# Low parts of a times b computed by VectorE in every token tile, in a fused linear-attention and feed-forward kernel

### What does this kernel compute?

```python
for t in range(S):                      # B, H, S, D = 4, 8, 768, 48
    cur = u * outer(k[t], v[t])
    y[t] = r[t] @ (state + cur)
    state = w[t][:, None] * state + outer(k[t], v[t])
x = y.transpose(0, 2, 1, 3).reshape(3072, 384)
a, b = x @ w1, x @ w2                   # 384 -> 1024
x = ((a * b) @ w3) @ w_out              # 1024 -> 1024 -> 384
h = x @ w_in                            # 384 -> 2048
out = (h * clip(h + 3, 0, 6) / 6) @ w_out2
```

### Which lines change?

The low part `abl` is taken by VectorE in tiles 0 to 4 as well, in the slot after the one that made `ab`, behind that slot's attention work. All waits for GpSimd's count of low parts become waits for VectorE's.

```diff
                 if i == 0:
-                    pe.wait_ge(*((dve_lo, f + 1) if m == LAST else (pool_lo, KF * m + f + 1)))
+                    pe.wait_ge(dve_lo, KF * m + f + 1)
...
             e.wait_ge(act_hi, KF * m + f)
-            e.wait_ge(*((dve_lo, f) if m == LAST and f else (pool_lo, KF * m + f)))
+            e.wait_ge(dve_lo, KF * m + f)
...
-    def pool_ab_lo(e, m, f):
+    def dve_ab_lo(e, m, f):
+
         e.wait_ge(act_hi, KF * m + f + 1)
         at = (KF * m + f) % BUFS
-        nc.gpsimd.tensor_tensor(abl[:, at, :], ab[:], abh[:, at, :].bitcast(FP32), ALU.subtract).then_inc(pool_lo, 1)
-
-    def dve_ab_lo(e, f):
-
-        e.wait_ge(act_hi, KF * LAST + f + 1)
-        at = (KF * LAST + f) % BUFS
         nc.vector.tensor_tensor(abl[:, at, :], ab[:], abh[:, at, :].bitcast(FP32), ALU.subtract).then_inc(dve_lo, 1)
...
             for slot in range(SLOTS):
                 dve_round(dve, ln, n, n % NG, slot, n // NG % 2)
+                for m, f in ends(*slot_before(n, slot), "b") if n >= NG else []:
+                    dve_ab_lo(dve, m, f)
                 for part in w12_parts(n, slot):
                     dve_w12_lo(dve, part)
...
+        for m, f in ends(ROUNDS - 1, SLOTS - 1, "b"):
+            dve_ab_lo(dve, m, f)
         for f in range(KF):
             dve_ab_mult(dve, LAST, f)
-            dve_ab_lo(dve, f)
+            dve_ab_lo(dve, LAST, f)
...
             for slot in range(SLOTS):
-                for m, f in ends(*slot_before(n, slot), "b") if n >= NG else []:
-                    pool_ab_lo(pool, m, f)
                 pool_round(pool, lp, n, n % NG, slot)
-        for m, f in ends(ROUNDS - 1, SLOTS - 1, "b"):
-            pool_ab_lo(pool, m, f)
```

More of the change, by code:

```diff
@@ L250, in program @@
     pool_link = sem("pool_link")
-    pool_ruk, pool_lo, pool_dec = (
-        sem("pool_" + x) for x in ("ruk", "lo", "dec"))
+    pool_ruk, pool_dec = (sem("pool_" + x) for x in ("ruk", "dec"))
     HEAD = ((0, D), (HALF, HALF + D))
```

### What did one profiled run look like?

One profiled execution on the slowest core, in us unless ns is written; L12 is line 12 of the kernel. 1 busy time (PEld: TensorE's weight loads), 2 busy tenths in 40 slices (PEclk: granted clock), 3 DMA queues, 4 the chain that ended last, 5 costly groups with the idle time before them and its releaser, 6 DMA issues.

```text
span 852.2 us, 19091 instructions
## 1 busy us (share of the span) xinstructions
PE 839.2 (98%) x8235; PEld 670.2 (79%) x8235; DVE 498.5 (58%) x633; ACT 343.5 (40%) x678; POOL 111.5 (13%) x86
## 2 busy tenths in 40 slices
PE   9989999999999999999999999999999999999998
PEld 5556778778778777788888888888888888888886
DVE  7868879789798888881354533433433433433332
ACT  2546454453552452552344433333323333333222
POOL 1110323423413323321000000000000000000000
PEclk9989999999999999999999999999999999999999
DMA  9934315045034043103002001001001001000001
GB/s 330 344 80 118 73 49 120 27 94 118 25 98 97 26 118 83 39 27 148 39 1 111 1 1 38 1 0 38 1 1 37 1 1 37 0 0 37 0 0 38
DMA packets 12270, 51.02 MB, mean 60 GB/s; under 512 B 1856, under 2 KB 1984, under 8 KB 10464
## 3 DMA queue, kind: packets, MB, share of 16 engines
q1 hardware_dynamic: 11904, 48.83, 19.7%
q10 hardware_dynamic: 288, 1.05, 0.3%
HBM read 45.16 MB, written 4.72 MB: 59 GB/s over the span
## 4 chain that ended last, share of the span: by engine, by line
PE 83%; DVE 12%; issue 2%; DMA 1%; ACT 1%; DVEq 0%; ACTq 0%
PE bank L948 23%; PE bank L734 19%; PE bank L970 11%; PE bank L747 9%; PE HB L970 8%; DVE X L538 5%; PE PT L970 4%; PE HB L310 2%; PE HB L331 2%; PE bank L821 1%; DVE T L542 1%; DVE XR L622 1%; DMA X<-in_rkT 1%; PE HB L320 1%; PE HB L365 1%
## 5 line engine op out<-in xcount | busy, mean ns | idle before, releaser
L1151 DVE SCALAR_TENSOR_TENSOR graw<-gt,bank 128x512 f32<-128x512 f32 x95 | 65.3, 688 | 169.3 <-ACT gt L1058 169.3
L1058 ACT ACTIVATE gt<-bank 128x512 f32<-128x512 f32 x95 | 56.8, 598 | 179.3 <-PE bank L948 179.3
L734 PE MATMUL bank<-xh,w12h 128*128 128x512 f32 x288 | 114.8, 399 | 0.3 <-DVE ab L774 0.3
L734 PE MATMUL bank<-xh,w12l 128*128 128x512 f32 x288 | 114.3, 397 | 0.0
L734 PE MATMUL bank<-xl,w12h 128*128 128x512 f32 x288 | 113.8, 395 | 0.0
L948 PE MATMUL bank<-zh,wih 128*128 128x512 f32 x288 | 112.0, 389 | 0.0
L948 PE MATMUL bank<-zl,wih 128*128 128x512 f32 x288 | 112.0, 389 | 0.0
L948 PE MATMUL bank<-zh,wil 128*128 128x512 f32 x288 | 112.0, 389 | 0.0
L1153 DVE TENSOR_TENSOR gl<-graw,gh 128x512 fp32r<-128x512 f32 x95 | 65.8, 692 | 66.4 <-ACT gh L1062 66.4
L1062 ACT ACTIVATE gh<-graw 128x512 fp32r<-128x512 f32 x95 | 60.0, 632 | 72.0 <-DVE graw L1151 72.0
L538 DVE TENSOR_TENSOR X<-X,T 128x1024 f32<-128x1024 f32 x60 | 83.6, 1394 | 2.9 <-ACT XR L432 0.5
(11 more groups left out here) (139 smaller groups left out, 1476.5 us busy)
## 6 DMA issues: line engine op xcount, KB each, us to landing
nrk<-in_rk SPq DMA_DIRECT2D x11, 768.0 KB, 7.5
X<-in_rkT SPq DMA_DIRECT2D x20, 384.0 KB, 7.2
nv<-in_vp SPq DMA_DIRECT2D x12, 512.0 KB, 4.1
out_y<-osb SPq DMA_DIRECT2D x18, 256.0 KB, 2.1
W<-in_wT SPq DMA_DIRECT2D x22, 192.0 KB, 3.5
w<-in_w3T SPq DMA_DIRECT2D x8, 512.0 KB, 9.4
w12raw<-in_w SPq DMA_DIRECT2D x3, 1024.0 KB, 14.8
wiraw<-in_w_in SPq DMA_DIRECT2D x1, 3072.0 KB, 11.0
```

The costliest lines, as they stand in the source:

```text
L734: last = nc.tensor.matmul((pa if kind == "a" else pb)[:, :], lhs, (xh, xl, xh)[part][par][:, kk, :], start=(i == 0), stop=(i == UP // 2 - 1))
L1058: nc.scalar.activation(gt[:], hb[f % 2][:, :], ACT.Relu, bias=3.0).then_inc(act_t, 1)
L1151: nc.vector.scalar_tensor_tensor(graw[:], gt[:], 6.0, hb[f % 2][:, :], ALU.min, ALU.mult).then_inc(dve_g, 1)
```

### How long did it take before?

| | |
|---|---|
| time, median of 3 (lowest to highest) | 852.73 us (852.4 to 853.07) |
| the profiled execution: time, span | 853.95 us, 852.2 us |
| granted TensorE clock, mean | 0.995 |
| busy: TensorE, VectorE, ScalarE, GpSimd | 839.2 (98%), 498.5 (58%), 343.5 (40%), 111.5 us (13%) |
| 80 to 400 us, rows of 40 us: TensorE, VectorE | 39.5 to 40.0, 23.2 to 36.0 us |
| low parts by GpSimd (L785): count, median, longest | 40, 1298 ns, 2141 ns, from 87.6 to 402.4 us |
| GpSimd idle before them, until ScalarE's high part | 210.4 us |

### Did it help?

New time over old: 0.9975, so close to no change.

The changed kernel takes 851.34 us (median of 20 runs, 849.18 to 852.37); the kernel before, run beside it, took 853.12 us (20 runs, 851.78 to 856.17). The ratio is 0.9975, 95% interval 0.9967 to 0.9983: a gain of 0.25%, or 2.1 us (the medians lie 1.78 us apart).

The account below looks back on a forecast made before the run. The prediction took TensorE to set the pace, with VectorE right behind. A gain up to 1.5 us, a loss of about 1 us and perhaps another 0.5 in the first tile nearly cancel: 853.0 us, range 851.2 to 856.0.

Parts of the forecast that it names:

- The collision of the two engines: VectorE beside GpSimd's subtraction: product of pairs 1.67 instead of 0.69 us, three updates 4.71 instead of 3.69, about 1.0 us lost each.
- TensorE as the limit: Where the change acts, TensorE sets the pace; from 80 to 400 us it waits only 2.5 us for VectorE.
- The first costs 0.69: Critical stretch: the first added subtraction costs 0.69 us, saving 0.98 in an even round and nothing in an odd one.
- The last one: Third added subtraction of an even round's critical stretch: costs 0.69 us and saves 1.02.
- the middle one: Second added subtraction of an even round's stretch: lands in a 1.08 us wait and shows as about 0.3 us.
- The slack takes about 0.5: Odd rounds: of a net +0.7 us on VectorE, its slack before TensorE waits absorbs about 0.5 us.
- Up to 1.5 us: Gain on TensorE from some five even rounds, each with a net -0.3 us on VectorE's critical stretch.
- Perhaps another 0.5: First tile, where VectorE also splits w12: a further loss of perhaps 0.5 us.
- The strongest way to a slower end: Odd-round slack under half a microsecond, or later products delaying TensorE's next column block: 0.7 us or more in ten rounds, 860 us.

### Why was the prediction wrong?

**The outcome.** The forecast was 853.0 us and most likely no change, with a chance of 0.17 for a gain of more than 0.2%. The measured gain is 2.1 us (ratio 0.9975, interval 0.9967 to 0.9983), with 851.34 us just inside the range of 851.2 to 856.0. The collision of the two engines was seen; the sizes of the terms were wrong. The forecast added a gain of 1.5 us in even rounds, a loss of about 1 us in odd rounds and one of 0.5 us in the first tile, so nothing in sum. Measured were a gain of 1.37 us behind the first tile, with no loss of the odd rounds left over in it, and a gain of 0.58 us in the first tile, 1.95 us in sum. The two losses that did not come are the miss.

**The main cause.** GpSimd's subtraction held up VectorE's instructions that read two operands from SBUF, on a stretch for whose end TensorE waited. This critical stretch runs from the middle state to the half-scores `XR` on VectorE. The three updates of X took 4.71 us beside it and take 3.74 us without it. With a spare subtraction on GpSimd in the same places, and all real ones on VectorE, the updates took 4.71 us again and the kernel 863.68 us. With only blocks 3 and 7 of each tile moved, those beside the updates, two rounds took 65.17 us, as with all 40 moved (65.18; before 65.62).

**TensorE as the limit: right.** Added work on VectorE costs nothing while it stays within TensorE's time, and a shorter VectorE brings back only what TensorE waited for. With no low part at all the critical stretch was 1.2 us shorter than in the changed kernel, and two rounds still took 65.18 us.

**"The first costs 0.69": too much.** This is the main step that failed. The forecast charged the first and the last of the three added subtractions with a duration of 0.69 us. Put between two instructions of which the second waits for the first, it costs less: before, the left-over state `dec` and the product of pairs `T<-W` start 0.72 us apart where no subtraction of GpSimd holds them up; with a low part between them they start 1.21 us apart (222.03 and 223.24 us). The cost is 0.49 us. Two rows of before, the second for what follows:

```profile
257.48 0.69 DVE L578 TENSOR_TENSOR dec<-mid,T 128x512 f32<-128x512 f32 x1
258.20 0.69 DVE L542 TENSOR_TENSOR T<-W 128x512 f32<-128x512 f32 x1
...
277.77 1.22 DVE L661 TENSOR_TENSOR XR<-X,rec 128x1024 f32<-128x1024 f32 x1
```

The last one, ahead of the half-scores, changed the distance from the first of the three updates to `XR` from 4.75 to 4.25 us, a net of -0.50 where -0.33 was charged (0.69 for the subtraction, 1.02 for the hold, which measured 0.97). So the stretch from the middle state to the second half-scores changed by -0.77 us in an even round (22.00 to 21.23), against a forecast of -0.3, and by +0.21 us in an odd one (21.02 to 21.23), against +0.7. About 0.2 of each error is the first subtraction, 0.17 the last, and the rest the middle one, which showed as 0.22 for 0.3.

**"The slack takes about 0.5" of an odd round's loss: right in size, but nothing was left over.** The slack is the time by which VectorE is done with the half-scores before TensorE loads them. Before the change, the odd round's half-scores ended at 278.99 us and TensorE's load for them began at 279.56. A stretch longer by 0.21 us fits into these 0.57. The forecast loss of about 1 us on TensorE did not come: it was five times the 0.2 us by which 0.7 exceeds 0.5.

**"Up to 1.5 us" of gain: the right size for tiles 1 to 3, for a sharper reason.** TensorE's three waits of 0.83 us hold a gap of 0.35 us that every such block of scores has, whoever is late. What could be won is 0.48 us each, 1.4 in all; 1.37 were won. The 1.5 us of the forecast were five rounds of 0.3 us; what was there to win were three waits. That the two sums come out alike is luck.

**"Perhaps another 0.5" of loss in the first tile: wrong in sign.** This is the second step that failed, and about 1.1 us of the miss. The forecast counted VectorE's extra work there (it also splits w12) and no hold. The tile became 0.58 us shorter, all of it in the first of its two rounds (37.15 to 36.53 us; the second 33.87 to 33.91). Three holds fell on that round before: an update of X took 2.19 us and another 1.72 instead of 1.23, and the left-over state 0.98 instead of 0.69. The product of a and b behind the first of these came late for TensorE, as the waits of the weight loads say, before and then after:

```profile
PEld bank L734 <- DVE ab L774: 0.7, 1, 0.7
```
```profile
PEld bank L733 <- DVE ab L773: 0.3, 1, 0.3
```

That wait is as long as before (0.70 us) with only blocks 3 and 7 moved, where the update still takes 2.19 us, and 0.33 us with only the other six moved, where it doesn't. This makes 0.3 to 0.4 of the 0.58 us; where the rest comes from is not shown, and each tile's figure is from one execution.

**The strongest way to a slower end** (slack in odd rounds below half a microsecond, 860 us) did not come about. How near it was shows when blocks 3 and 7 stay on GpSimd: the odd stretch grows to 21.72 us, by 0.70, TensorE waits 0.53 instead of 0.35 us, and the gain of the even rounds is all but used up (65.53 us per two rounds, 853.22 us in all).

**Which instructions are held.** The updates, which read two SBUF operands, took 4.71 instead of 3.74 us beside GpSimd's subtraction. The low part of x, which reads PSUM and SBUF, took 0.56 us beside it and 0.55 without. And where both engines subtract, GpSimd in one slot began 0.05 us after VectorE's low part, and it was GpSimd that took 1.80 us, against 1.29 where it began first. In the Trainium skill, "SBUF — State Buffer", section "Who interferes with whom", says that a VectorE instruction with two SBUF inputs contends with a GpSimd instruction that reads SBUF, one with at most one such input outside the two-port modes does not, and which of the two blocks is decided by the order of issue. The traces agree on all three.

### What carries over to other kernels?

A subtraction that looks free on an idle GpSimd can be dearer than on a VectorE that is busy eight or nine tenths: compare the same VectorE instruction with and without a GpSimd instruction beside it before counting the latter as off the path. Where both engines work in SBUF, move first those GpSimd instructions that lie beside VectorE's two-operand work on the stretch that TensorE waits for; here 10 of 40 carried all the gain of the later tiles. To price an instruction that is put in, take start-to-start distances around the place, not its duration, and take from a wait the part that the same instruction shows when nobody is late.

### What did the runs show that was not expected?

- Three added subtractions of 0.69 us lengthened VectorE's critical stretch by 1.20 us, not 2.07: 21.23 us in the changed kernel against 20.03 us in one with no low part in tiles 0 to 4.
- TensorE's weight load for a block of scores stands 0.35 us after the last one also when the scores have long been there (1.57 us earlier in the kernel without low parts: they ended at 275.30 us, the load began at 276.87). The trace puts such a gap down to VectorE when it ended shortly before, and to "issue" when it did not. TensorE's matmuls show no idle time at such a gap.
- Holds by GpSimd's other work remain after the change. `TC<-T` (TENSOR_SCALAR, 128x128), on the critical stretch, takes 1.82 us in most rounds, before and after, while GpSimd multiplies `nrk`, and 0.23 us where it does not. And one low part, now VectorE's, took 1.36 us beside the same GpSimd instruction (93.39 us); this is the longest in the 668/685/1361 ns above.
- The masked copy of the diagonal (COPY_PREDICATED, mask, data and output in SBUF) is held as well: 1.64 us before, 1.34 after, and 2.09 us where both engines subtract and GpSimd's decayed state comes with it.
- Up to the masked copy ahead of the first low part the six kernels run the same instructions, and yet it started between 77.21 and 79.09 us. Where the granted clock from 40 to 80 us was 0.91 it started at 78.25, 78.56 and 79.09 us; where it was 0.96, at 77.21, 77.34 and 78.33. This spread is as large as the effect itself, and only distances behind that point, or many timed runs, tell kernels apart here.
